# Joining a block's exponentials into one step and holding the first loads of v, in a kernel of attention and two feed-forward layers

## The chip, the cores and the metric

The kernel runs on one core of one Trainium2 chip. The metric is the device time of one execution in microseconds (us). The engines are TensorE (PE in the profile; its weight loads are PEld), VectorE (DVE), ScalarE (ACT), GpSimd (POOL) and SyncE (SP), which here only issues DMAs.

## The reference

Local attention with memory keys over 4 x 8 heads of 768 positions, then a layer with a cosine gate, then a layer with the maximum of three products. Cut to what matters:

```python
for c in range(nc):                       # chunks of 32 queries
    k_full = np.concatenate([mem_k, k_ctx], axis=2)      # 8 + 16 + 32 + 8 keys
    v_full = np.concatenate([mem_v, v_ctx], axis=2)
    scores = scale * np.matmul(q_c, k_full.transpose(0, 1, 3, 2))
    scores = scores - np.max(scores, axis=-1, keepdims=True)
    a = np.exp(scores)
    a = a / (np.sum(a, axis=-1, keepdims=True) + 1e-09)
    out[:, :, c_start:c_end] = np.matmul(a, v_full)
# x: 3072 tokens x 512, from out
h = x @ w_in;  g = h * np.cos(h);  x = g @ w_out                   # 512 -> 2048 -> 512
h = np.maximum(np.maximum(x @ w1, x @ w2), x @ w3);  y = h @ w_out  # 512 -> 768 -> 512
```

## The kernel before

Each engine's program is written out by hand, in order, with semaphores between engines; nothing is scheduled by a tool. The 3072 tokens are 8 blocks of 384 (NBLK), each of 3 sub-blocks of 128 (NSUB). Attention of the next block runs inside the first layer's product of the present block, so that TensorE is fed by both.

**One sub-block of attention** n goes through these steps. SyncE loads q and k (`load_qk`, line 344) and v (`load_v`, line 354, two DMAs for two halves of the partitions, one semaphore that wants both). TensorE makes the scores (`scores_of`, line 648) and counts `qk_done`. VectorE takes the row maximum and subtracts it (`shift`, lines 1158 and 1162), ScalarE takes the exponential in place (`exps`, line 889), VectorE sums, adds the small constant, inverts and multiplies (`sums` and `normalise`, lines 1170, 1174, 1177 and 1183; "the division" is line 1183). TensorE transposes the probabilities (`turn_probs`, line 660), ScalarE copies them out of PSUM (`copy_probs`, line 895), TensorE multiplies them with v (`values`, line 677, which counts `pv_done`), and ScalarE and VectorE split the result into a high and a low part (`x_high`, lines 900 and 904; `x_low`, line 1189).

**The first layer of block t** runs over 16 columns f of 128 of the 2048 hidden units (`hidden`, lines 634 to 636, or 697 and 700 for the very first column): each product is three matmuls, high with high, high with low, low with high. Two columns make a tile: ScalarE evacuates it (`evacuate`, lines 914 and 917), VectorE takes the turns (`turn`, line 1201), ScalarE the sine and the square (`cosine`, lines 922 and 924), VectorE the gate (`gated`, line 1206), and GpSimd stores it. Sine and exponential need different tables of ScalarE; a table load stands in the trace wherever it goes from one to the other.

**The order around the change.** In block t the attention of block t + 1, with sub-blocks n, n + 1, n + 2, is placed by column: scores of n and n + 1 after f = 0 (f = 1 in block 0), those of n + 2 after f = 3, transposes of n and n + 1 after f = 7, their products with v after f = 9. ScalarE takes the exponentials of n and n + 1 ahead of its evacuation in column 3 and that of n + 2 ahead of the one in column 5. In block 0 they stand one place earlier, behind the evacuations of columns 1 and 3. VectorE sums and divides in column 5, first n and n + 1 in one step, then n + 2.

**The opening** is attention of block 0 alone, with TensorE filling its gaps with products of an identity into a spare bank (`fill`, line 727). SyncE issues from the start, with no wait: q and k of sub-blocks 0, 1, 2, then v of 0 and 1, the weights of the first hidden column (`load_wi`, line 359), v of 2 and the next weights. ScalarE casts the weights to their high part (`high_wi`, line 908). SyncE's next loads wait until the second sub-block's products with v are done.

After the 8 blocks come the second product of the first layer and the second layer, whose order the change leaves alone. `prob` is one SBUF buffer for the three sub-blocks of a block, 512 columns each.

Of the kernel before, what the change touches and what calls it, by code (L numbers as in the profile page):

```python
# [21 lines left out]
NSUB = BLK // SUB  # L22
# [55 lines left out]
def program(nc, qk_in, v_in, w1_in, w2_in, y_dram, out):  # L78
    ctx = ExitStack()
    with ctx:  # L80
# [167 lines left out]
        def x_pair(t, part):  # L248
            return x_at(t)[:, part, :, 0:2 * SUB].rearrange("p (h b) t -> p b h t", b=2)

        def steps(n):
            t, j = divmod(n, NSUB)
            return n + 1 if t == 0 else NSUB + 2 * (t - 1) + (2 if j == 2 else 1)
# [82 lines left out]
        def _(sp):  # L336
            def load_qk(n):
                if n > 3 * NSUB + 1:
                    sp.wait_ge(qk_done, n - 1)
                elif n == 3 * NSUB + 1:  # L340
                    sp.wait_ge(qk_done, 2 * NSUB + 1)
                elif NSUB <= n < 3 * NSUB:
                    sp.wait_ge(qk_done, n - 2)
                sp.dma_start(qk_at(n), qk_in[n, :, :].rearrange("p (a x) -> p a x", a=PAIRS)).then_inc(qk_sem(n)[0], 16)

            def load_v(n):
                if n > 3 * NSUB + 1:
                    sp.wait_ge(pv_done, n - 1)
                elif n == 3 * NSUB + 1:
                    sp.wait_ge(pv_done, 2 * NSUB + 1)  # L350
                elif NSUB <= n < 3 * NSUB:
                    sp.wait_ge(pv_done, n - 2)
                for odd in range(2):
                    sp.dma_start(vals_at(n)[head_rows(odd), :].rearrange("p (b r x) -> p b r x", b=2, r=2),
                                 v_in[n, :, :].rearrange("(r p) (b o x) -> o p b r x", r=2, b=2, o=2)[odd, :, :, :, :])\
                      .then_inc(v_sem(n)[0], 16)
# [92 lines left out]
            load_qk(0)  # L449
            load_qk(1)  # L450
            load_qk(2)
            load_v(0)
            load_v(1)
            load_wi(0)
            load_v(2)
# [428 lines left out]
        def _(act):  # L884
            def exps(j0, j1, done):

                act.wait_ge(shifted, done)
                p = prob[:, j0:j1, :, :].rearrange("p j s x -> p (j s x)")
                act.activation(p, p, ACT.Exp, scale=SCALE).then_inc(exp_done, 1)  # L889

            def copy_probs(n):
                act.wait_ge(pt_done, n + 1)
                if n >= 2:
                    act.wait_ge(pv_done, n - 1)
                act.copy(prob_t(n), turned(n)).then_inc(pt_copied, 1)
# [10 lines left out]
            def high_wi(f):  # L906
                act.wait_ge(wi_landed[f], 16)
                act.copy(w_in(f)[:, 0, :, :], raw_wi[f].rearrange("p (k c) -> p k c", k=KT)).then_inc(wi_high, 1)
# [78 lines left out]
            exps(1, 2, 2)  # L987
            copy_probs(0)
            exps(2, 3, 3)
            high_wi(0)  # L990
            x_high(0)
            copy_probs(1)
            copy_probs(2)
            x_high(1)
            x_high(2)
# [3 lines left out]
            for t in range(NBLK):  # L999
                n = NSUB * (t + 1)  # L1000
                last = t == NBLK - 1
                for f in range(NF):
                    if not last and t and f == 3:
                        exps(0, 2, n + 2)
                    if not last and t and f == 5:
                        exps(2, 3, n + 3)
                    if not last and f == 7:
                        copy_probs(n)
                    if f % 2:
                        i = FPAIRS * t + f // 2  # L1010
                        evacuate(i)
                        if t == 0 and f == 1:
                            exps(0, 2, n + 2)
                        elif t == 0 and f == 3:
                            exps(2, 3, n + 3)
                        if not last:
                            if f == 7:
                                copy_probs(n + 1)
                            elif f == 9:
                                copy_probs(n + 2)  # L1020
                            elif f == 13:
                                x_high(n + 2)
                        if i:
                            cosine(i - 1)
                    if t == 0:
                        for g in range(4, NF):
                            if HIGH_WI[g] == f:
                                high_wi(g)
                    if not last and f == 10:
                        x_high_pair(n)  # L1030
                    if 1 <= t < 6 and f == 8:
                        high_w1(t - 1)
                    if last:
                        if f == 0:
                            high_w1(5)
                        elif f == 4:
                            high_g(0, 0)
                            high_g(0, 1)
                        elif f == 8:
                            high_g(1, 0)  # L1040
                            high_g(1, 1)
                        elif f == 12:
                            high_g(2, 0)
                            high_g(2, 1)
# [94 lines left out]
        def _(dve):  # L1139
# [27 lines left out]
            def sums(j0, j1, count, exps):  # L1167

                dve.wait_ge(exp_done, exps)
                dve.tensor_reduce(ssum[:, j0:j1, :, :],  # L1170
                                  prob[:, j0:j1, :, :].rearrange("p j s (o k) -> p (j s o) k", o=2),
                                  X, ALU.add).then_inc(sum_done, 1)
                dve.wait_ge(sum_done, count)
                dve.tensor_scalar(sden[:, j0:j1, :, :], ssum[:, j0:j1, :, :], 1e-9, None, ALU.add)\
                   .then_inc(den_done, 1)
                dve.wait_ge(den_done, count)
                dve.reciprocal(sinv[:, j0:j1, :, :], sden[:, j0:j1, :, :]).then_inc(inv_done, 1)
# [118 lines left out]
            for t in range(NBLK):  # L1296
                n = NSUB * (t + 1)
                last = t == NBLK - 1
                for f in range(NF):
                    if not last:  # L1300
                        if f == 0:
                            shift(n)
                            shift(n + 1)
                        elif f == 3:
                            shift(n + 2)
                        elif f == 5:
                            sums(0, 2, steps(n), steps(n))
                            normalise(0, 2, steps(n))
                            sums(2, 3, steps(n + 2), steps(n + 2))
                            normalise(2, 3, steps(n + 2))  # L1310
                        elif f == 9 and t == 0:
                            low_wi(12)
                    if f % 2:
                        i = FPAIRS * t + f // 2
                        turn(i)
                        if f == 13 and not last:
                            x_low(n + 2)
                        if i:
                            gated(i - 1)
                    if not last and f == 10:  # L1320
                        x_low_pair(n)
                    if t == 0:
                        for g in (*range(4, 12), *range(13, NF)):
                            if LOW_WI[g] == f:
                                low_wi(g)
                    if 1 <= t < 7 and f == 6:
                        sums_w1(t - 1)
                    if t == 6 and f == 14:
                        sums_g(0)
                    if 1 <= t < 6 and f == 14:  # L1330
                        low_w1(t - 1)
                    if last:
                        if f == 0:
                            sums_g(1)
                        elif f == 2:
                            low_w1(5)
                        elif f == 4:
                            low_g(0, 0)
                            low_g(0, 1)
                        elif f == 7:  # L1340
                            sums_w1(6)
                        elif f == 8:
                            low_g(1, 0)
                            low_g(1, 1)
                        elif f == 10:
                            sums_g(2)
                        elif f == 12:
                            low_g(2, 0)
                            low_g(2, 1)
                        elif f == 14:  # L1350
                            sums_w1(7)
# [201 lines left out]
```

## Time and profile before

| | us |
|---|---|
| median of 3 runs | 957.77 |
| lowest and highest | 956.9, 958.86 |
| the profiled execution | 957.33 |
| its span, first to last instruction | 955.5 |
| busy: PE, DVE, ACT, POOL | 940.2, 683.4, 525.9, 182.5 |

The profile is of one execution, and its span is 1.83 us shorter than that execution's time. Times in the trace count from the span's start. A row of a timeline gives start, duration, engine, line, operation, tiles and shapes, how many were merged, and in brackets how long the engine was idle before it and what ended that. "issue" there means that nothing the profile shows ended it. The granted clock of TensorE is given as a share, 1.00 for 2.4 GHz and 0.50 for 1.2 GHz.

### The profile page before, as it was taken

Reading aid. Unit: us, or ns where it says so; the run is one execution under the profiler, and the core shown is the slowest. Engines: PE = TensorE matmul, PEld = TensorE weight load, DVE = VectorE, ACT = ScalarE, POOL = GpSimd, SP = SyncE. Lnnn points to the kernel's source line nnn. Section 1 sums busy time; section 2 is a strip of 40 time slices with the busy share of each in tenths; the row PEclk is TensorE's granted clock in tenths of the full one; section 3 lists DMA queues with packets and bytes.
Section 4 is the critical chain, followed back from the end, with each engine's and each line's share of the span. In section 5 each row is a group of like instructions: output and inputs, shape, how many; then the busy total and the mean of one; then the engine's idle time right before and its main releaser. Section 6 shows DMA issues by size and latency. Waiting matters only on the chain.

```text
span 955.5 us, 21225 instructions
## 1 busy us (share of the span) xinstructions
PE 940.2 (98%) x9008; PEld 919.4 (96%) x9008; DVE 683.4 (72%) x945; ACT 525.9 (55%) x699; POOL 182.5 (19%) x207
## 2 busy tenths in 40 slices
PE   8999999999999999999999999999999999999998
PEld 5989999999999999999999999999999999999998
DVE  4677667666766788889989889767546447678871
ACT  2688797978879895344433445434224225344541
POOL 0011212121121222000100002942000001567620
PEclk8999999999999999999999999999999999999999
DMA  7993457465564353345364442331031211325532
GB/s 200 298 313 124 136 179 225 155 210 151 188 182 138 124 191 135 99 148 171 113 221 133 128 139 88 132 122 57 34 113 53 71 62 56 122 98 183 191 116 78
DMA packets 65310, 135.59 MB, mean 142 GB/s; under 512 B 5568, under 2 KB 27584, under 8 KB 65216
## 3 DMA queue, kind: packets, MB, share of 16 engines
q1 hardware_dynamic: 54848, 98.58, 32.5%
q0 software_dynamic: 10368, 35.66, 10.5%
q8 instruction: 71, 1.16, 0.5%
q14 instruction: 23, 0.19, 0.1%
HBM read 87.03 MB, written 47.19 MB: 140 GB/s over the span
## 4 chain that ended last, share of the span: by engine, by line
PE 79%; DVE 10%; ACT 7%; issue 2%; DMA 2%; SPq 0%; DVEq 0%; ACTq 0%
PE ps L634 24%; PE ps L636 24%; PE ps L635 24%; PE ps L677 3%; DVE units L1243 3%; PE ps L660 1%; PE ps L648 1%; ACT work L922 1%; ACT units L942 1%; ACT work L917 1%; ACT work L914 1%; ACT L922 1%; DVE work L1183 1%; DVE ssum L1170 1%; ACT L889 1%
## 5 line engine op out<-in xcount | busy, mean ns | idle before, releaser
L634 PE MATMUL ps<-units 128*128 128x384 f32 (+1 forms) x1936 | 603.9, 312 | 1.8 <-DVE units L1243 1.3
L636 PE MATMUL ps<-units 128*128 128x384 f32 (+1 forms) x1936 | 600.2, 310 | 0.0
L635 PE MATMUL ps<-units 128*128 128x384 f32 (+1 forms) x1936 | 600.0, 310 | 0.0
L634 PEld LDWEIGHTS ps<-units 128*128 128x128 f32 x1936 | 367.5, 190 | 4.4 <-DVE units L1243 1.7
L635 PEld LDWEIGHTS ps<-units 128*128 128x128 f32 x1936 | 367.6, 190 | 0.0
L636 PEld LDWEIGHTS ps<-units 128*128 128x128 f32 x1936 | 367.5, 190 | 0.0
L942 ACT CAST units<-work 128x1024 fp32r<-128x1024 f32 x96 | 85.8, 939 | 122.3 <-DVE work L1229 115.1
L1094 ACT COPY work<-ps 128x384 f32<-128x384 f32 (+1 forms) x144 | 63.5, 454 | 149.1 <-PE ps L636 148.0
L1243 DVE TENSOR_TENSOR units<-work,units 128x1024 fp32r<-128x1024 f32 x96 | 101.5, 1099 | 8.7 <-ACT units L942 8.7
L531 POOL DMA_DIRECT2D g_dram<-work x64 | 46.7, 729 | 303.8 <-DVE work L1206 303.8
L1201 DVE SCALAR_TENSOR_TENSOR work<-work 128x768 f32<-128x768 f32 x64 | 61.1, 955 | 44.4 <-ACT work L917 44.2
L1206 DVE SCALAR_TENSOR_TENSOR work<-work 128x768 f32<-128x768 f32 x64 | 61.3, 957 | 40.4 <-ACT work L924 40.3
L914 ACT ACTIVATE work<-ps 128x768 f32<-128x768 f32 x64 | 51.6, 806 | 34.3 <-PE ps L636 34.3
L1422 DVE TENSOR_TENSOR work<-work,ps 128x384 f32<-128x384 f32 (+1 forms) x48 | 24.8, 517 | 58.6 <-PE ps L636 58.5
L917 ACT ACTIVATE work<-ps,rounder 128x768 f32<-128x768 f32 x64 | 57.3, 896 | 2.7 <-DVE work L1206 2.7
L924 ACT ACTIVATE work<-work 128x768 f32<-128x768 f32 x64 | 54.2, 846 | 2.0
L922 ACT ACTIVATE work<-work 128x768 f32<-128x768 f32 x64 | 54.6, 853 | 0.2
L555 POOL DMA_DIRECT2D work<-w_in x18 | 9.8, 547 | 223.2 <-DVE units L1268 131.7
L1278 DVE TENSOR_TENSOR units<-work,units 128x1792 fp32r<-128x1792 f32 x18 | 39.7, 2207 | 13.8 <-ACT units L982 13.7
L1443 DVE TENSOR_TENSOR work<-work,ps 128x384 f32<-128x384 f32 (+1 forms) x48 | 24.9, 518 | 25.3 <-PE ps L636 25.0
L967 ACT CAST units<-work 128x768 fp32r<-128x768 f32 x28 | 22.9, 836 | 22.7 <-DVE work L1263 18.6
L1448 DVE TENSOR_TENSOR work<-work 128x1152 f32<-128x1152 f32 x24 | 34.4, 1432 | 0.8
(92 smaller groups left out, 795.8 us busy)
## 6 DMA issues: line engine op xcount, KB each, us to landing
g_dram<-work POOLq DMA_DIRECT2D x64, 384.0 KB, 3.2
work<-g_dram SPq DMA_DIRECT2D x48, 512.0 KB, 3.8
work<-qk_in SPq DMA_DIRECT2D x18, 768.0 KB, 6.1
work<-w_in POOLq DMA_DIRECT2D x40, 256.0 KB, 3.7
h_dram<-work SPq DMA_DIRECT2D x24, 384.0 KB, 2.9
work<-h_dram SPq DMA_DIRECT2D x18, 512.0 KB, 4.0
work<-y_dram SPq DMA_DIRECT2D x8, 768.0 KB, 6.6
out<-work SPq DMA_DIRECT2D x22, 256.0 KB, 2.3
```

Of the source, the lines that this page charges most:

```text
L634: pe.matmul(o, wh, mh, start=start, stop=False, skip_group_check=onto)
L635: pe.matmul(o, wh, ml, start=False, stop=False, skip_group_check=onto)
L636: return pe.matmul(o, wl, mh, start=False, stop=stop, skip_group_check=onto)
L914: act.activation(hid(i), hidden_banks(i), ACT.Copy, scale=1.0 / (2 * PI)).then_inc(u_copied, 1)
L917: act.activation(ang(i), hidden_banks(i), ACT.Identity, scale=1.0 / (2 * PI), bias=rounder[:, :])\
L922: act.activation(ang(i), ang(i), ACT.Sin, scale=BELOW_PI).then_inc(sin_done, 1)
L924: act.activation(ang(i), ang(i), ACT.Square, scale=ROOT_TWO).then_inc(square_done, 1)
L942: act.copy(operand(9 + n % 3)[:, 0, q, :], graw[n % 2][:, q, :]).then_inc(g_high, 1)
L1094: act.copy(tile[:, 0:span_of(n)], bank).then_inc(copied, 1)
L1201: dve.scalar_tensor_tensor(out=ang(i), in0=ang(i), scalar=ROUND, in1=hid(i), op0=ALU.subtract, op1=ALU.subtract).then_inc(r_done, 1)
L1206: dve.scalar_tensor_tensor(out=hid(i), in0=ang(i), scalar=1.0, in1=hid(i), op0=ALU.subtract, op1=ALU.mult).then_inc(g_done, 1)
L1243: low = dve.tensor_tensor(g[:, 1, q, :], graw[n % 2][:, q, :], g[:, 0, q, :].bitcast(F32), ALU.subtract)
```

## The change

Two things are moved. First, in blocks 1 to 6 ScalarE takes the exponentials of all three sub-blocks in one instruction ahead of its evacuation in column 5; the step in column 3 is gone. VectorE's two steps of sums and divisions stay as they are; as there are fewer exponentials, the count that each waits for is worked out by a new function, `exps_before`. Block 0 and the opening keep their steps. Second, in the opening SyncE waits for the second sub-block's scores before it issues the first load of v, and for the third's before the second load of v; all that stands behind on SyncE waits with them. ScalarE's cast of the first weights moves behind the second copy of turned probabilities.

```diff
--- before.py
+++ after.py
@@ -247,6 +247,10 @@
 
         def x_pair(t, part):
             return x_at(t)[:, part, :, 0:2 * SUB].rearrange("p (h b) t -> p b h t", b=2)
+
+        def exps_before(n):
+            t, j = divmod(n, NSUB)
+            return n + 1 if t == 0 else NSUB + 1 if t == 1 and j < 2 else NSUB + t + 1
 
         def steps(n):
             t, j = divmod(n, NSUB)
@@ -449,7 +453,9 @@
             load_qk(0)
             load_qk(1)
             load_qk(2)
+            sp.wait_ge(qk_done, 2)
             load_v(0)
+            sp.wait_ge(qk_done, 3)
             load_v(1)
             load_wi(0)
             load_v(2)
@@ -987,9 +993,9 @@
             exps(1, 2, 2)
             copy_probs(0)
             exps(2, 3, 3)
-            high_wi(0)
             x_high(0)
             copy_probs(1)
+            high_wi(0)
             copy_probs(2)
             x_high(1)
             x_high(2)
@@ -1000,10 +1006,8 @@
                 n = NSUB * (t + 1)
                 last = t == NBLK - 1
                 for f in range(NF):
-                    if not last and t and f == 3:
-                        exps(0, 2, n + 2)
                     if not last and t and f == 5:
-                        exps(2, 3, n + 3)
+                        exps(0, NSUB, n + NSUB)
                     if not last and f == 7:
                         copy_probs(n)
                     if f % 2:
@@ -1304,9 +1308,9 @@
                         elif f == 3:
                             shift(n + 2)
                         elif f == 5:
-                            sums(0, 2, steps(n), steps(n))
+                            sums(0, 2, steps(n), exps_before(n))
                             normalise(0, 2, steps(n))
-                            sums(2, 3, steps(n + 2), steps(n + 2))
+                            sums(2, 3, steps(n + 2), exps_before(n + 2))
                             normalise(2, 3, steps(n + 2))
                         elif f == 9 and t == 0:
                             low_wi(12)
```

ScalarE in block 1, columns 3 and 5 before: from the end of the cosine of column 1 (lines 922, 924) to the cosine of column 3 and the second exponential (`work` holds all of these tiles; the columns tell them apart).

```order
L889 ACT_TABLE_LOAD
L889 ACTIVATE work<-work 128x1024 [waits shifted]
L914 ACTIVATE work<-ps 128x768 [waits g_stored1,h_done]
L917 ACTIVATE work<-ps,rounder 128x768 [waits g_done]
L922 ACT_TABLE_LOAD
L922 ACTIVATE work<-work 128x768 [waits r_done]
L924 ACTIVATE work<-work 128x768 [waits sin_done]
L889 ACT_TABLE_LOAD
L889 ACTIVATE work<-work 128x512 [waits shifted]
L914 ACTIVATE work<-ps 128x768 [waits g_stored2,h_done]
```

The same place now (lines are 6 higher):

```order
L920 ACTIVATE work<-ps 128x768 [waits g_stored1,h_done]
L923 ACTIVATE work<-ps,rounder 128x768 [waits g_done]
L928 ACTIVATE work<-work 128x768 [waits r_done]
L930 ACTIVATE work<-work 128x768 [waits sin_done]
L895 ACT_TABLE_LOAD
L895 ACTIVATE work<-work 128x1536 [waits shifted]
L920 ACTIVATE work<-ps 128x768 [waits g_stored2,h_done]
```

The exponential of 1024 columns and two table loads are gone from ahead of the cosine of column 3, and 1536 columns stand where 512 stood.

SyncE at the start, before: the loads of q and k, of v (`work`, `early_v0` and `early_v1` are v of sub-blocks 0, 1 and 2) and of the first weights.

```order
L344 DMA early_qk1<-qk_in 128x1536
L354 DMA work<-v_in 64x4x256 x2
L354 DMA early_v0<-v_in 64x4x256 x2
L359 DMA raw_wi0<-w1_in 128x512
L354 DMA early_v1<-v_in 64x4x256 x2
L344 DMA work<-qk_in 128x1536 [waits qk_done,pv_done]
```

And now (lines are 4 higher):

```order
L348 DMA early_qk1<-qk_in 128x1536
L358 DMA work<-v_in 64x4x256 [waits qk_done]
L358 DMA work<-v_in 64x4x256
L358 DMA early_v0<-v_in 64x4x256 [waits qk_done]
L358 DMA early_v0<-v_in 64x4x256
L363 DMA raw_wi0<-w1_in 128x512
L358 DMA early_v1<-v_in 64x4x256 x2
L348 DMA work<-qk_in 128x1536 [waits qk_done,pv_done]
```

The loads keep their order; two waits on the count of score products stand ahead of the first and the second pair for v.

## Rows read from the trace of the kernel before

**Rows 1.** The page: busy us by engine, and a DMA queue (packets, MB, share).

```profile
PE 940.2 (98%) x9008; PEld 919.4 (96%) x9008; DVE 683.4 (72%) x945; ACT 525.9 (55%) x699; POOL 182.5 (19%) x207
...
q8 instruction: 71, 1.16, 0.5%
```

**Rows 2.** TensorE's waits: line, waited for, us in all, times, longest.

```profile
PE ps L660 <- DVE work L1183: 6.3, 7, 2.6
PE ps L677 <- issue: 2.1, 1, 2.1
```

**Rows 3.** Timeline of TensorE in block 1, columns 3 and 7 (start, us, what).

```profile
81.51 0.86 PE L648 MATMUL ps<-early_qk 64*32 64x64 f32 x64
...
90.55 0.34 PE L636 MATMUL ps<-units 128*128 128x384 f32 x1
...
91.49 0.77 PE L660 MATMUL ps<-ident,work 128*128 128x128 f32 x5 [0.60 <-DVE work L1183]
```

**Rows 4.** Timeline of ScalarE in block 1, columns 1 to 5.

```profile
77.45 0.81 ACT L914 ACTIVATE work<-ps 128x768 f32<-128x768 f32 x1 [2.73 <-PE ps L636]
...
79.82 0.85 ACT L924 ACTIVATE work<-work 128x768 f32<-128x768 f32 x1
80.68 1.28 ACT L889 ACT_TABLE_LOAD   x1
81.98 1.06 ACT L889 ACTIVATE work<-work 128x1024 f32<-128x1024 f32 x1
...
86.72 0.85 ACT L924 ACTIVATE work<-work 128x768 f32<-128x768 f32 x1
...
88.87 0.63 ACT L889 ACTIVATE work<-work 128x512 f32<-128x512 f32 x1
```

**Rows 5.** Timeline of VectorE in block 1: third shift, first sum, its division.

```profile
83.13 0.69 DVE L1162 TENSOR_TENSOR work<-ps,smax 128x512 f32<-128x512 f32 x1
...
88.47 1.21 DVE L1170 TENSOR_REDUCE ssum<-work 128x16 f32<-128x1024 f32 x1
...
90.21 1.23 DVE L1183 TENSOR_TENSOR work<-work,sinv 128x1024 f32<-128x1024 f32 x1
```

**Rows 6.** Timeline of the opening: TensorE, and one copy of ScalarE.

```profile
7.20 0.85 PE L648 MATMUL ps<-early_qk 64*32 64x64 f32 x64
...
12.02 0.59 ACT L895 COPY prob_turned<-ps 128x512 f32<-128x512 f32 x1 [1.85 <-PE ps L660]
...
12.70 0.42 PE L677 MATMUL ps<-prob_turned,work 64*64 64x32 f32 x13
...
15.26 1.70 PE L677 MATMUL ps<-prob_turned,work 64*64 64x32 f32 x51 [2.13 <-issue]
...
23.50 1.93 PE L677 MATMUL ps<-prob_turned,early_v 64*64 64x32 f32 x64
...
26.23 2.68 PE L697 MATMUL ps<-units 128*128 128x384 f32 x8
```

**Rows 7.** DMA queues from 2 to 12.5, 12.5 to 12.7, and 17 to 17.1.

```profile
q1 hardware_dynamic: 1483, 3.35, 99.3%
...
q8 instruction: 1, 0.02, 42.7%
...
q8 instruction: 1, 0.02, 69.8%
```

**Rows 8.** Issues at 2.96, 191.01 and 223.84: KB each, us to landing.

```profile
work<-v_in SPq DMA_DIRECT2D x1, 256.0 KB, 8.6
...
work<-v_in SPq DMA_DIRECT2D x1, 256.0 KB, 5.5
...
v_other<-v_in SPq DMA_DIRECT2D x1, 256.0 KB, 4.1
```

**Rows 9.** Stretches of the opening and block 0: length, busy us of PE, PEld, DVE, ACT, POOL; clock; DMA.

```profile
14.84:28.48 13.64, 13.22 (x202) 11.11 (x202) 4.44 (x9) 3.87 (x7) 0.00 (x0) 0.50 0.59 177
28.50:40.00 11.50, 11.48 (x243) 10.55 (x242) 7.84 (x13) 7.87 (x12) 0.00 (x0) 1.00 1.06 332
```

## The prediction

> **What bounds the kernel now.** I read the page first, then TensorE's waits, then the two places where it waits. TensorE is busy 98% of the span [rows 1], so only a stretch in which TensorE itself stops, or runs at the lower clock, can give time back. Its waits for other engines name one place above all: the transposes at line 660 waited for the division at line 1183 seven times, 6.3 us in all, the longest 2.6; and once, at line 677, TensorE stood still 2.1 us with no releaser [rows 2]. The longest of the seven belongs to block 0. The six others share 6.3 - 2.6 = 3.7 us, about 0.6 each, and they lie in blocks 1 to 6, which are those in which the change joins the exponentials. The single stop lies in the opening, whose loads the change holds back. The two parts touch different stretches and add up.
>
> **Part 1, the exponentials of blocks 1 to 6.** In block 1 TensorE ends column 7 of the first layer's product at 90.9 and starts the transposes at 91.49, 0.60 late [rows 3]. Back from there: the division of the first two sub-blocks starts at 90.21 and takes 1.23, the first sum starts at 88.47 [rows 5], so sums, reciprocals and that division take 2.97 from 88.47 to 91.44. VectorE, in order, stood behind line 1206, which waited for a cosine of ScalarE; ScalarE ended it at 87.57 (86.72 + 0.85), late because a table load of 1.28 and an exponential of 1.06 stood before the evacuation (rows at 80.68 and 81.98), and a second load before the cosine [rows 4].
>
> After: ScalarE has nothing of the softmax in column 3. Its evacuation there starts when TensorE ends the column, about 81.55 (the third score's matmuls start at 81.51 [rows 3]). An evacuation and cosine without a table load took from 77.45 to 80.67, 3.22 [rows 4]; so this one ends at about 84.8, against 87.57. Then the load (1.28) and the joined exponential. No row shows 1536 columns: 1024 took 1.06 and 512 took 0.63 [rows 4], 0.43 for each further 512, so 1.49; its bounds are 1.1 (nothing for the added columns) and 1.7 (both one after the other). It ends at 87.6. The third shift, on which it now waits too, starts its last step at 83.13 and takes 0.69 [rows 5], so it is ready a second before ScalarE. Line 1206 gets its cosine at 84.8 and is out of the way at 85.8. Sums start at 87.65, 0.8 earlier than 88.47, the division ends at 90.6, and TensorE is free at 90.9. So the wait goes entirely, with 0.2 to 0.3 us in hand: **6 x 0.60 = 3.6 us**, bounds 2.4 (with 1.7 for the exponential and a little more lost) and 3.7. The saved table loads, two in each of six blocks, are ScalarE's time and buy nothing besides: 2.57 per block are off TensorE's path. What is late next is nothing that the waits show; the copies of the turned probabilities come earlier too. The joined step holds back the evacuation queued behind it on ScalarE, which starts near 87.6; before, it stood behind the second exponential, which ended at 89.5 (88.87 + 0.63 [rows 4]), so that is earlier as well. The sums of the third sub-block stay behind those of the first two, and cost nothing new.
>
> **Part 2, the held loads.** The stop: the products with v of sub-block 0 start at 12.70 (released by ScalarE's copy, which ends at 12.61), do 13 of 64, stop for 2.13 and go on at 15.26 [rows 6]. No semaphore and no load ends that stop. The instruction queue moved 1.16 MB in 71 packets, which over the 2 x 9008 records of TensorE [rows 1] is 64 B each, so a packet of 16 KB is 256 of TensorE's instructions: I read q8 as TensorE's code. From 2 to 12.5 the trace has no packet of it, only the load queue at 99% of 16 engines; one starts in 12.5 to 12.7 (its 42.7% of 16 engines for 0.2 us are 1.4 us) in the midst of the loads of v; TensorE goes on 2.7 us later [rows 7]. So TensorE ran out of code because its next piece came behind queued loads. After, at the moment when the piece was probably asked for (half a piece earlier and more, in the second score at 7.20 [rows 6]), the queue holds the rest of the loads of q and k, 2 to 3 us at most, and no v. I expect the piece by about 11, and no stop at 13.1.
>
> What takes its place: v of sub-block 0. Its first load is now issued when the second score ends, 7.20 + 0.85 = 8.05, its second some 0.65 later, at 8.75. Landing took 8.6 us from issue under the full queue, 5.5 and 4.1 at two later places where little else moved [rows 8]. 8.6 is not near: at 8.75 only one load of q and k is ahead of it. So 12.9 to 14.3; I take 13.3, near the 4.1, as the early issues of SyncE are not slowed. The products then run from 13.3 to 14.3 at the upper clock or to 15.3 at the lower one (1.93 for 64 at 1.2 GHz [rows 6], taken as half of that at 2.4), against 16.96: **1.7 to 2.7 us**, with 0.6 to 3.1 as outer bounds.
>
> The clock adds to this. The granted clock is 0.50 (1.2 GHz) from 14.84 to 28.48, after the stop, and 1.00 (2.4 GHz) after that [rows 9]. TensorE is busy 13.22 of those 13.64 us, so if it stayed at 2.4 GHz up to 6.6 us would come back; ScalarE's copies between transposes and products (0.59 each [rows 6]) do not shrink, so 4 at the most beyond the 2.7. Without the stop TensorE idles only some 0.6 us, from the 12.70 at which it could start to 13.3, and I expect the clock to hold at that place. But the next piece of code is due 128 matmuls later: 51 products, fills, 8 transposes and 64 products on, that is just ahead of the third sub-block's products. Its packet started at 17.0 [rows 7]; plus 2.7 it is usable at 19.7 if it starts as before. At 2.4 GHz TensorE would be there at about 18.3 (14.3 + 1.8 for fill, transposes and copy + 1.0 + 1.2 for transposes and copy), so it waits 1.4 us there, and then the clock probably falls. At the lower clock the third products take 1.9 and end near 21.7, against 25.43 (23.50 + 1.93): 3.7 earlier, and I take off 0.4 for the last columns of the opening that were at 2.4 GHz before. **Part 2 is 3.3 us**, bounds 0.6 and 6.7. The weights of the first layer wait for the second products and so come earlier with them; SyncE's loads behind the held ones (first weights, third v) land 0.5 to 1 us later, and the first weights, due at 26.23 before [rows 6], have over 5 us in hand. The cast of these weights moves behind a copy on ScalarE, and is as far from its user.
>
> In block 0 the exponentials stay in two steps and the 2.6 us wait stays; its chain hangs on TensorE's scores and moves along.
>
> **The sum.** 957.33 (the profiled execution, 955.5 in its span) - 3.6 - 3.3 = 950.4. It lies 0.44 under the median 957.77, so as a median about **950.9**.
>
> **A rule against it.** In the rows the code packet waited while the load queue was full. The Trainium skill, "DMA: Bandwidth & Descriptors", section "Queues, rings and completion order", says that each engine takes turns between its queues after every packet. By that a fetch would pass queued loads, so the stop would have another cause and the hold would give nothing; that is rival C. The trace as far as it goes speaks against it, with no fetch between 2 and 12.5.
>
> **The rivals.**
> A, the forecast: both parts, the clock falls late. 949.5 to 952. Chance 0.42.
> B, the clock falls near 14.8 as before, because the wait for v is as long as the 14.3 bound has it. For it: the clock fell after a stop there. Against: the wait is shorter. Part 2 is then 1.7 or less: 957.77 - 3.6 - 1.6 = 952.6. Chance 0.22.
> A+, no second wait for code and the clock holds. For it: the second packet may come sooner with fewer loads ahead. Part 2 near 6: 948.2. Chance 0.16.
> C, the hold gives nothing: the code is late all the same, or v lands at 15 and takes the stop's place. Only part 1: 954.2, or 0.5 more where v is later still. Chance 0.10.
> D, the change does not do what it says in the blocks: the division is still the last to come, as the margin is but 0.3 us (the joined exponential longer than 1.7, or VectorE held elsewhere). Part 2 alone: 954.5; with only a tenth or two left of part 2 no change. Chance 0.07.
> E, slower. The joined exponential waits for the third shift. If VectorE made that shift only behind line 1206, it would end at 84.8 + 0.96 + 1.4 = 87.2, the sums start at 90.0 and TensorE wait 2.1 instead of 0.6: 6 x 1.5 = 9 lost, 957.8 + 9 - 3.3 = 963.5. It decides once that shift ends after 85.6. Against it: it ended at 83.82 and stands ahead of line 1206 in the order. Chance 0.03.
>
> **Range and chances.** A, B and A+ reach from 948.2 to 952.6; C and D add to 954.5. I leave out E, the slow end of C and the part of A+ below 948: 948.0 to 954.4. This kernel can be told from no change at about 0.2%, 1.9 us. All of A, B, A+ and most of C and D are faster by more: 0.92; within: 0.05; slower 0.03.
>
> **What would show it.** Right: TensorE's waits name line 660 (then line 664) once, in block 0, and in blocks 1 to 6 no gap before it; ScalarE has six table loads at the exponentials instead of twelve; the code packet starts before 11; the products of sub-block 0 run through without a stop, from about 13.3; the first layer's first matmul starts at 22 to 24 instead of 26.23. Wrong: a stop within the first products; a wait for v that ends after 15; sums in the blocks after 88 on block 1's scale; the clock at 0.5 from before 15 to 28.

## The result, and the profile after

| | us, median | lowest and highest | against the kernel before, with 95% interval |
|---|---|---|---|
| before, 7 runs beside the changed kernel | 957.42 | 955.88, 958.86 | |
| changed kernel, 7 runs | 952.93 | 948.87, 954.46 | 0.9946 [0.9925, 0.9968] |
| the same again, 6 runs on another occasion | 951.45 | 949.83, 953.94 | 0.9948 [0.9934, 0.9963] |

The changed kernel is 0.5% faster, 4.5 us by the medians. The prediction was 950.9 with a range of 948.0 to 954.4, so the time lies inside. Its two terms lie outside their bounds: the joined exponentials gave 5.6 us where 2.4 to 3.7 was forecast, and the held loads, forecast at 0.6 to 6.7, gave nothing that can be told from no change.

The profiled execution took 948.87 (span 947.1), the fastest of the seven. Read it with that in mind; two more, further down, are of executions of 951.53 and 949.83.

**TensorE's waits after** answer to [rows 2]: who waited for whom, us in total, times, longest.

```profile
PE ps L666 <- DVE work L1187: 2.3, 2, 2.0
PE ps L733 <- issue: 2.1, 1, 2.1
...
PE ps L654 <- issue: 1.3, 1, 1.3
PE ps L683 <- DMA early_v<-v_in: 0.8, 1, 0.8
PE ps L683 <- DMA work<-v_in: 0.5, 1, 0.5
```

Of the seven waits for the division the 2.0 of block 0 is left (the other 0.3 is in the opening). The stop without a releaser, 2.1 us, is still there, but at line 733, a filling product, and not in the first products with v. There is a second such stop of 1.3 at line 654, in scores, where the kernel before had a gap of 0.24. And two waits for v are new.

**Block 1 after**, which answers to [rows 3 to 5]: timeline of TensorE, ScalarE and VectorE (start, us, what).

```profile
88.93 0.34 PE L642 MATMUL ps<-units 128*128 128x384 f32 x1
89.10 1.07 PE L666 MATMUL ps<-ident,work 128*128 128x128 f32 x8
...
79.99 0.81 ACT L920 ACTIVATE work<-ps 128x768 f32<-128x768 f32 x1 [0.95 <-PE ps L642]
...
82.36 0.85 ACT L930 ACTIVATE work<-work 128x768 f32<-128x768 f32 x1
83.22 1.28 ACT L895 ACT_TABLE_LOAD   x1
84.52 1.49 ACT L895 ACTIVATE work<-work 128x1536 f32<-128x1536 f32 x1
85.92 0.79 ACT L920 ACTIVATE work<-ps 128x768 f32<-128x768 f32 x1
...
86.04 1.22 DVE L1174 TENSOR_REDUCE ssum<-work 128x16 f32<-128x1024 f32 x1 [1.84 <-ACT work L895]
...
87.79 1.23 DVE L1187 TENSOR_TENSOR work<-work,sinv 128x1024 f32<-128x1024 f32 x1
```

TensorE was 1.62 ahead of the kernel before at this place (88.93 against 90.55). Add 1.62 to each start and the rows stand where the prediction put them: sums from 87.66 (forecast 87.65), the joined exponential 1.49 long (1.49), the division over at 90.64 (90.6). The transposes now start 0.17 after the last matmul, as the matmuls of the first layer do one after another, with no wait.

**The opening after**, which answers to [rows 6, 7]: timeline of TensorE.

```profile
13.19 1.16 PE L683 MATMUL ps<-prob_turned,work 64*64 64x32 f32 x64 [0.53 <-DMA work<-v_in]
...
16.63 1.14 PE L683 MATMUL ps<-prob_turned,early_v 64*64 64x32 f32 x64 [0.78 <-DMA early_v<-v_in]
...
20.49 1.01 PE L733 MATMUL ps<-ident 128*128 128x256 f32 x2 [2.14 <-issue]
...
21.43 1.93 PE L683 MATMUL ps<-prob_turned,early_v 64*64 64x32 f32 x64
...
24.16 2.53 PE L703 MATMUL ps<-units 128*128 128x384 f32 x8
...
36.94 0.78 PE L654 MATMUL ps<-early_qk 64*32 64x64 f32 x56 [1.28 <-issue]
```

The first products run through, from 13.19. They end 2.6 earlier than before, the second products about 3.9 earlier. Then TensorE stops for 2.14 ahead of the third products and once more, for 1.28, in block 0's third score. Two DMA windows, 8.4 to 8.5 and 17.8 to 17.9, show the code packets (packets, MB, share of 16 engines):

```profile
q8 instruction: 1, 0.02, 63.4%
...
q8 instruction: 1, 0.02, 83.4%
```

The first came 4 us earlier than before, as forecast; the second at 17.8, against 17.0 before, and TensorE went on 2.7 us after it, as it had after the first one before.

Where the 8.4 us between the two profiled spans lie, by the start of block 0's and of block 6's transposes: 49.85 before and 48.22 after, 1.6 gained in the opening and block 0; 300.31 and 293.22, 5.5 more in blocks 1 to 6; 1.3 behind them. Of the last, 1.0 is a wait for line 1243 near 402 that this execution didn't have and that another of the changed kernel (the one of 949.83) had in full, so it is no gain of the change.

### The profile page after: what moved, and what is told of

It reads as the page before. It is cut to its first block, busy times and chain, and to the rows that moved or that the text cites. A ratio compares the mean times of both kernels' runs of the same rounds, so it can differ in the third digit from the quotient of the medians.

```text
span 947.1 us, 21207 instructions
## 1 busy us (share of the span) xinstructions
PE 935.0 (99%) x9008; PEld 916.1 (97%) x9008; DVE 682.7 (72%) x945; ACT 510.2 (54%) x681; POOL 180.6 (19%) x207
## 4 chain that ended last, share of the span: by engine, by line
PE 88%; DVE 7%; ACT 2%; issue 1%; DMA 1%; SPq 0%; POOL 0%; DVEq 0%; POOLq 0%; ACTq 0%
PE ps L640 27%; PE ps L642 27%; PE ps L641 27%; DVE units L1247 3%; PE ps L683 3%; PE ps L654 2%; PE ps L666 1%; ACT units L948 1%; PE ps L733 1%; DVE units L1272 1%; DMA early_v<-v_in 1%; DVE work L1233 1%; DVE work L1231 0%; DVE units L1227 0%; PE ps L703 0%
## 5 line engine op out<-in xcount | busy, mean ns | idle before, releaser
L1210 DVE SCALAR_TENSOR_TENSOR work<-work 128x768 f32<-128x768 f32 x64 | 61.2, 957 | 28.6 <-ACT work L930 28.4
```

The source lines that it names most:

```text
L1210: dve.scalar_tensor_tensor(out=hid(i), in0=ang(i), scalar=1.0, in1=hid(i), op0=ALU.subtract, op1=ALU.mult).then_inc(g_done, 1)
```

## The experiments

The theory behind these runs: the joined step is worth 0.9 us per block, and the held loads move the code stop from the first to the third products and into block 0, so that little is left of them. The rival: the prediction's own sum, 3.6 and 3.3.

**Part 1 alone** (twice). The edit against the changed kernel:

```diff
-            sp.wait_ge(qk_done, 2)
             load_v(0)
-            sp.wait_ge(qk_done, 3)
             load_v(1)
...
+            high_wi(0)
             x_high(0)
             copy_probs(1)
-            high_wi(0)
```

> Part 1 alone: the exponentials joined in blocks 1 to 6, the loads of v and the cast as before. In the trace of the changed kernel TensorE reached the transposes of each of these blocks some 0.8 us earlier and the products behind them another 0.15, 0.9 per block, where the prediction had 0.60. Theory: the parts add, so this kernel is 6 x 0.9 = 5.5 us under the one before (951.9), with the stop of 2.1 us in the first products still there. Rival (0.60 per block, the rest from elsewhere): 3.6 under, 953.8.

Measured: 949.51 (949.29 to 951.87), ratio 0.9928 [0.9916, 0.9939]. That is under both numbers, so it was run again beside the changed kernel:

> The joined exponentials alone, a second time, beside the changed kernel on one chip. Its first times lay at 949.3 with a mean clock of 0.998 three times, and at 951.0 to 951.9 with 0.995 twice; its blocks gave 5.5 us. Theory (the two parts add, the rest is how long the clock stays low in the opening and block 0): 949.3 to 952, in two groups that go by the clock. Rival (the join gives 7.9 by itself): all near 949.5.

> The changed kernel a third time, beside the joined exponentials alone. Theory (its two holds only move the stop): no faster than the joined exponentials alone, 949 to 954.5 in two groups, the slower with a longer second code stop or with the clock fallen near 50. Rival (the holds are worth the 3.3 of the prediction): 3 us under the joined exponentials alone.

Measured: 951.8 (950.21 to 952.9), ratio 0.9944 [0.9927, 0.9960], and 951.45 for the changed kernel. The join alone is as fast as the whole change. Timeline of the first of the two, block 1 and block 6 (the transposes are line 664 here):

```profile
88.25 1.07 PE L664 MATMUL ps<-ident,work 128*128 128x128 f32 x8
...
292.41 1.06 PE L664 MATMUL ps<-ident,work 128*128 128x128 f32 x8
```

and of the kernel before, block 6:

```profile
300.31 0.87 PE L660 MATMUL ps<-ident,work 128*128 128x128 f32 x6 [0.61 <-DVE work L1183]
```

From block 1 to block 6 these are 204.16 and, with 91.49 of [rows 3], 208.82: 4.66 in five blocks, 0.93 each. Six blocks make 5.6 us. The changed kernel gives the same, 293.22 - 89.10 = 204.12. In the thirteen profiles of this study this distance is 204.1 to 204.3 with the join and 208.8 to 209.0 without. What the join's first set had above 5.6 goes with the clock; with one profile of each set that is argued, not shown. Its profiled execution had the lower clock for 3.4 us in the opening and no longer; the profiled execution of the second set had it for all of 15.73 to 29.36 and again in block 0 (length, busy us of PE, PEld, DVE, ACT, POOL, clock, DMA share and GB/s; the first row is of the first set):

```profile
15.49:18.88 3.39, 3.39 (x57) 3.04 (x54) 1.81 (x3) 1.10 (x2) 0.00 (x0) 0.50 0.47 102
```

```profile
15.73:29.36 13.63, 13.63 (x203) 11.51 (x203) 3.74 (x6) 3.97 (x7) 0.00 (x0) 0.50 0.53 172
49.86:53.26 3.40, 2.81 (x12) 2.82 (x13) 3.30 (x7) 1.91 (x4) 0.00 (x0) 0.50 1.01 417
```

Block 0's transposes started at 47.37 in the first and at 50.45 in the second, 3.1 apart, and block 1's 4.4 apart (88.25 and 92.66).

**Part 2 alone.** The edit is the change without its parts on `exps` and `exps_before`. The cast of the first weights moves with the two holds in every run that has them, so it was never tried by itself; in the profile of the changed kernel it ended at 18.35 and the copy behind it on ScalarE started at 18.39, two us before TensorE went on.

> Part 2 alone: the loads of v held and the cast moved, the exponentials as before. Theory (the stop for code only moves): the first code packet starts before 9, the stop in the first products is gone, a stop of about 2.1 us stands ahead of the third products near 18 and one of about 1.3 in block 0 near 36, and the whole is 1 to 2.5 us under the kernel before (955 to 956.4). Rival (the prediction's sum): 3.3 under, 954.1, with no stop in block 0.

Measured: 957.55 (954.67 to 962.21, 12 runs), ratio 1.0006 [0.9994, 1.0018]: no gain at all, less than the theory allowed. Its timeline, TensorE:

```profile
21.18 1.01 PE L729 MATMUL ps<-ident 128*128 128x256 f32 x2 [2.48 <-issue]
...
38.57 0.78 PE L650 MATMUL ps<-early_qk 64*32 64x64 f32 x56 [1.95 <-issue]
...
49.85 1.09 PE L662 MATMUL ps<-ident,work 128*128 128x128 f32 x8 [1.95 <-DVE work L1185]
```

The stops are where the theory has them, and longer, 2.48 and 1.95. TensorE comes to the transposes of block 0 at 49.85, to the hundredth where it came in the first profile of the kernel before (47.64 in the second, below). Then the clock falls for 3.4 us, which the profile of the kernel before doesn't show in block 0:

```profile
51.27:54.67 3.40, 3.40 (x13) 3.40 (x12) 3.23 (x5) 1.91 (x4) 0.74 (x1) 0.50 0.83 340
```

**Two more profiles of the changed kernel**, and one of the kernel before.

> The changed kernel once more, for a second profile. Its times lay at 948.9 to 949.1 twice and at 952.0 to 954.5 five times, and the profile is of the first kind. If the clock decides, an execution of the second kind has the lower clock for longer in the opening, or has it later; if the code stops decide, their lengths differ; if neither, the difference lies behind the first layer, where the kernel before had a wait of 1.0 us near 402 that the changed one's profile has not.

Measured: 951.53, with the second code stop at 3.30 instead of 2.14, the one in block 0 at 1.78 instead of 1.28, and the clock down in block 0:

```profile
21.27 0.59 PE L733 MATMUL ps<-ident 128*128 128x256 f32 x2 [3.30 <-issue]
...
37.21 0.78 PE L654 MATMUL ps<-early_qk 64*32 64x64 f32 x56 [1.78 <-issue]
```

```profile
49.41:52.81 3.40, 3.40 (x13) 3.40 (x12) 3.37 (x6) 1.91 (x4) 0.56 (x1) 0.50 0.95 389
```

So clock and code stops both differ from the first profile, and so does the third place that the expectation names. At block 0's transposes this execution was 0.27 behind the first (48.49 and 48.22), at block 1's 1.81 (90.91 and 89.10), with the lower clock between the two; behind block 6 another 0.8 came, where the wait near 402 stood again (0.9). The third profile, of 949.83 in the set of 6 runs, has code stops of 1.67 and 0.76, block 0's transposes at 48.11 and no lower clock in block 0.

> The kernel before once more, for a second profile of its opening. Theory (the opening's length goes with the clock and with the stop): the stop of about 2.1 us in the first products is there again, the clock is low for 3.4 to 13.7 us, and the first layer's first matmul starts between 23.9 (as in the kernel with joined exponentials alone, whose opening is the same program) and 26.3.

Measured: 955.54. The stop (2.24) is there, the clock was low for 3.4 us in the opening, and the first layer's first matmul started at 24.19, two us earlier than in [rows 6]. But the wait for the division in block 0 was longer, and then the clock fell there too:

```profile
47.64 1.20 PE L660 MATMUL ps<-ident,work 128*128 128x128 f32 x5 [3.10 <-DVE work L1183]
```

```profile
47.82:51.22 3.40, 3.40 (x15) 3.40 (x15) 3.30 (x7) 1.39 (x3) 0.00 (x0) 0.50 1.05 373
```

Its lead over the first profile was 2.2 at block 0's transposes and 0.6 at block 1's (90.91 and 91.49), with the lower clock between the two. An opening that ends earlier is no gain yet; block 0 can take it back.

**One filling product less**, in the kernel before, to see whether the stop goes by a count of instructions.

```diff
             turn_probs(0)
-            fill(7, 3)
             values(0)
```

> The kernel before without the one filling product between the first transposes and the first products with v (two matmul records; its result is used by nobody). Theory (TensorE runs out of code at a fixed count of its instructions): the stop in the first products comes two matmuls later, after 15 of 64 instead of 13, and lasts about as long, with the code packet near 12.5. Rival (the stop belongs to v, to a time or to the products themselves): it stays after 13, or moves in time alone.

Measured (timeline, TensorE):

```profile
12.70 0.43 PE L677 MATMUL ps<-prob_turned,work 64*64 64x32 f32 x15 [0.72 <-issue]
15.53 1.51 PE L677 MATMUL ps<-prob_turned,work 64*64 64x32 f32 x49 [2.40 <-issue]
```

15 and 49 in place of 13 and 51 [rows 6]: two matmuls taken out, two more done before the stop, so it isn't tied to a place in the products. The stop starts at the same time as before (13.1), so this run alone doesn't tell a count from a time; the counts of all profiles do. Up to this stop the trace has 221 matmuls and 222 weight loads, and 449 instructions of TensorE in all, here and in the five other profiles without the first two holds, and the last of these started anywhere from 12.79 to 13.69. The stop ahead of the third products comes behind instruction 705 in all four profiles with the first two holds alone, and the one in block 0's third score behind 1217 wherever it stands. 705 is 449 + 256, and 1217 is 705 + 2 x 256: whole packets. TensorE runs out of code.

**All three holds**: the third v and the second weights wait too. Against the changed kernel:

```diff
             load_v(1)
             load_wi(0)
+            sp.wait_ge(pv_done, 1)
             load_v(2)
             load_wi(1)
```

> The changed kernel with one more wait: the third v and the second weights are issued only when the first products with v are done. Theory (a code packet waits behind loads that were queued ahead of it): the second code packet, at 17.8 in the changed kernel, starts 1 to 1.5 us earlier, the stop of 2.1 us ahead of the third products falls to under 1, and the third products start near 20 instead of 21.4; time 1 to 2 us under the changed kernel. Rival (queues take turns, the loads in the queue don't matter): the packet stays at 17.5 to 18, the stop stays, and the time is the same or later by what the third v lands later.

Measured: 947.19 (946.4 to 948.38), ratio 0.9896 [0.9882, 0.9910], the fastest kernel of this study, 4 to 6 us under the changed one's two sets and more than expected. The clock no longer fell: its mean over the span was 1.000 in all four executions, against 0.995 to 0.996 for the changed kernel. TensorE's waits, and the clock from 6.8 to 60:

```profile
PE ps L684 <- DMA early_v<-v_in: 1.3, 1, 1.3
PE ps L655 <- issue: 0.7, 1, 0.7
PE ps L684 <- DMA work<-v_in: 0.7, 1, 0.7
PE ps L684 <- ACT prob_turned L902: 0.3, 1, 0.3
PE ps L734 <- issue: 0.3, 1, 0.3
```

```profile
6.80:60.00 53.20, 47.39 (x880) 41.03 (x883) 38.03 (x61) 35.71 (x53) 3.05 (x4) 1.00 0.99 290
```

The second code packet started at 16.1 instead of 17.8, and the fourth, at 31.6 (DMA windows 16.1 to 16.2 and 31.55 to 31.65):

```profile
q8 instruction: 1, 0.02, 67.2%
...
q8 instruction: 1, 0.02, 70.3%
```

The stop ahead of the third products is 0.3, and a wait of 1.3 for the held third v has taken part of its place.

**The third hold without the first two**, with the join:

> The joined exponentials, with the loads of the first two v not held, and only the third v and the second weights held until the first products with v are done. Theory (a code packet waits behind the loads queued ahead of it, and the first packet waits for the first two v): the stop of 2.1 to 2.3 us in the first products stays, and the time is that of the joined exponentials alone, 949.5 within 1. Rival (the third hold alone is what the kernel with all three holds gained by): 947.2.

Measured: 950.93 (949.93 to 953.57), ratio 0.9945 [0.9927, 0.9963], and the old stop in the old place:

```profile
13.48 0.42 PE L682 MATMUL ps<-prob_turned,work 64*64 64x32 f32 x13
16.01 1.00 PE L682 MATMUL ps<-prob_turned,work 64*64 64x32 f32 x51 [2.10 <-issue]
```

The time is outside the expected 949.5 within 1, a base that the join alone didn't keep in its second set (951.8). Neither the first two holds nor the third is worth anything alone; each code packet has to get past the loads ahead of it.

**All three holds without the join:**

> All three holds without the joined exponentials. Theory (the two parts add, and the changed kernel's own holds came to nothing because the time came back at the second code stop): the opening keeps 4 to 4.5 us, the blocks stay as before, and the time is 947.2 + 5.5 = 952.7 within 1. Rival (the holds help only together with the joined step): 956 to 957.5.

Measured: 952.96 (951.39 to 955.31, 10 runs), ratio 0.9967 [0.9956, 0.9978], as the theory has it. The three holds alone are worth 3.2 us by this ratio, with 1.1 to either side. With all holds in, 5.8 us by the medians and 6.8 by the ratios separate the kernel with the join from that without (on two occasions), against the 5.6 of six blocks: the parts add, within what the clock leaves open.

**A fourth hold**, for the code stop in block 0, on top of the three and the join:

```diff
             load_qk(NSUB + 2)
+            sp.wait_ge(qk_done, NSUB + 1)
             for f in range(6, 12):
```

> The kernel with the joined step and three holds, and a fourth: the weights of columns 6 to 11 wait for the second score of block 0. Theory (the third code stop, 0.7 us in block 0's third score, is again a packet behind queued loads): the packet that started at 31.6 starts near 29, the stop is gone and the time is 0.3 to 0.8 under 947.2, unless a late weight takes its place. Rival (the loads in the queue don't matter): packet and stop stay, and time is the same or up to 1.5 longer for the late weights.

Measured: 949.27 (949.1 to 950.12), ratio 0.9926 [0.9910, 0.9943]. The packet started in the window 28.5 to 28.6 instead of at 31.6, and no stop is left in block 0's scores. (The held loads were issued at 27.27, behind the first score of block 0 and not, as the expectation says, the second: the count begins with the three of the opening.) But the wait ahead of block 0's transposes rose from 2.0 to 3.3, behind which the clock fell. The packet (DMA window 28.5 to 28.6), TensorE's waits, and the clock:

```profile
q8 instruction: 1, 0.02, 65.8%
```

```profile
PE ps L668 <- DVE work L1189: 3.6, 2, 3.3
...
PE ps L642 <- DVE units L1149: 0.6, 1, 0.6
```

```profile
46.63:50.03 3.40, 3.40 (x13) 3.40 (x12) 3.37 (x6) 1.91 (x4) 0.61 (x1) 0.50 1.04 424
```

Removing the stop was right about its cause and wrong as a change, 2 to 3 us slower than without it. The held weights are not what came late. The 0.6 is for column 2, whose load was not held: it was issued at 18.64, against 18.80 with three holds, and was cast at 27.25, against 25.38. Why it landed later is not shown; waits of 0.2 to 0.4 for the same cast stand in three profiles without any hold. And the division hung on VectorE. Its third row maximum in block 0, in the changed kernel (with the step ahead of it, which waited for the score), with three holds and with four:

```profile
37.81 0.11 DVE L1160 MEMSET ps<- 32x64 f32 x1 [0.72 <-PE ps L654]
37.96 0.69 DVE L1162 TENSOR_REDUCE smax<-ps 128x8 f32<-128x512 f32 x1
```

```profile
35.05 0.69 DVE L1163 TENSOR_REDUCE smax<-ps 128x8 f32<-128x512 f32 x1
```

```profile
35.40 0.69 DVE L1164 TENSOR_REDUCE smax<-ps 128x8 f32<-128x512 f32 x1
```

Block 0's transposes started 10.26 us after this maximum in all thirteen profiles, within 0.01. With three holds VectorE was idle for 0.14 ahead of it, against 0.09 where it came straight from other work, so the stop of 0.7 ahead of that score cost the transposes next to nothing and there was next to nothing to win. With the fourth hold it came 0.35 later, behind the casts of the late weights, and TensorE 0.93 earlier: together the 1.28 by which the wait grew.

**What the holds do to the opening and block 0**, by the start of block 0's transposes in each profile:

| loads held | us |
|---|---|
| none | 49.85, 47.64, 48.16, 47.37, 50.45 |
| the first two of v | 48.22, 48.49, 48.11, 49.85 |
| the third v and second weights | 48.07 |
| all three | 45.31, 44.54 |
| all three, and six weights | 45.66 |

The first two holds alone stay within the spread of the kernels without holds; all three together gain 2 us and more on every one of them.

## Why the prediction was right, and where its steps were not

**Part 1: right mechanism, size off.** Shifted by 1.62, every start and duration of the chain in block 1 came within 0.06 us. The margin of 0.2 to 0.3 was counted to the modelled end of the last matmul; from start to start it was 0.08, with the division over at 89.02 (87.79 + 1.23) and the transposes starting at 89.10. The mis-sized term is the 0.60 per block; it measured 0.93. The idle time in [rows 3] is counted from the modelled end of the last matmul, 0.34 after its start. But a matmul of this form that needs not wait starts 0.17 after the one before it. The real wait was 91.49 - 90.55 - 0.17 = 0.77, and the row shows 0.17 less. The other 0.16 are at later seams of a block, mostly at the third sub-block's products, and no row of the waits had named them. 6 x 0.93 = 5.6 instead of 3.6.

**Part 2: the first half was right, the second not.** Right: the stop is a late code packet (it comes behind the same count of instructions, and the packet came earlier when the loads were held); the packet came before 11, at 8.4; the wait for v let the products start at 13.19, against 13.3; the first products ended 2.6 earlier, against 1.7 to 2.7. The clock held over them, and a second stop stood ahead of the third products, as the prediction had it.

The step that failed is the one after it, "so it waits 1.4 us there [...] 3.7 earlier". TensorE waited 1.7 to 3.3 there in the three profiles of the changed kernel, as the packet started at 17.8 to 18.7 instead of 17.0; in the first of them the second v had cost 0.8 ahead of that. The third products started at 21.4, 2.1 earlier than before and not 3.7, and the first layer's first matmul at 24.16 to 24.34, not at 22 to 24; two profiles without any hold have 24.19 and 23.98. And "its chain hangs on TensorE's scores and moves along" failed for block 0: coming earlier, TensorE met a code stop of 0.8 to 1.95 in the third score, where before it had one of 0.24 and VectorE did not wait for it. The packet had not come forward as TensorE had (34.0 to 35.8 with the two holds, 32.7 to 36.0 without, in the middle of the weights' loads). VectorE waited 0.2 to 1.3 for that score, and the division behind it was late by as much. Block 0's transposes came 1.4 to 1.7 earlier than in the first profile of the kernel before in the three profiles, and no earlier in part 2 alone; against its second profile they came 0.5 to 2.2 later. Where the clock fell behind them, more was gone. By its ratio part 2 cost 0.6 us with 1.2 to either side, where a gain of 3.3 was forecast.

So the total came out by luck in part: one term was 2.0 too small and the other 3.3 too large, and the errors had opposite signs. Of the rivals C came nearest, "the hold gives nothing"; but its reason, that the first packet is late all the same, was wrong, and its 954.2 rested on the 3.6. In the sum of E the table load stands behind the third shift; in the order of the change only the exponential waits for it, by which the sums would start at 88.7 (87.2 + 1.49) and not at 90.0, and E's loss would be near 1 us and not 9.

**The rule against it.** By the Trainium skill's page "DMA: Bandwidth & Descriptors", section "Queues, rings and completion order", a fetch would take its turn between loads. Three packets speak against that here: the first came at 12.6 with the loads of v queued and at 8.4 without, the second at 17.8 and at 16.1 with the third v held, the fourth at 31.6 and at 28.5 with six weights held. In this kernel the fetch waited behind what was queued.

**Left open.** Whether the clock falls in block 0 differs from execution to execution of one kernel, and no run here was made to decide it; what is shown is that it fell in seven of the profiles, six times behind and once near the end of a wait of 1.9 to 3.3 us ahead of the transposes, and that it did not in six others with a wait of 1.9 to 2.7. Why the first set of the join lay 2 us under the second is put down to that and to the length of the low clock in the opening; of each set one execution was profiled.

## What to carry to other kernels

A wait behind a matmul of 384 columns is 0.17 us longer here than its row says, since the row counts from the modelled end of that matmul; read the distance from start to start. When a stop of an engine without a releaser ends 2.3 to 3.0 us after the start of a code packet, as all of them did here, ask which packet is next and whether the same loads stand ahead of it: curing the first stop alone brought the engine to the second sooner and gave nothing, and curing both gave 3.2 us. Before curing a third, read who comes last to the next meeting point: in block 0 it was VectorE, and the stop cost next to nothing. An earlier opening counts only where the next stage's own chain starts earlier too.

## What the hardware showed that was not expected

TensorE's code comes by DMA, in packets of 256 instructions on a queue of its own, and the first packet started 4 us later with eight loads of v and weights (2 MB) queued than without. Stops of 2.1 to 2.6, 1.7 to 3.3 and 0.4 to 1.95 us for such packets stood in the first 40 us of these kernels, always behind instructions 449, 705 and 1217. And in the second set of the join TensorE was busy for all of 13.63 us at the lower clock, from 15.73 to 29.36: with products of 64 x 32, transposes and fillings up to 26.68, then with matmuls of 384 columns, behind 2.7 us of which the clock rose.
